# The tests of the expert tiles beyond the 24th: two rounds of a loop, or one chain of nested branches

**Trace summary.** The page is one execution under the profiler, slowest core; times in us unless marked ns, Lnnn a source line. Parts: engine busy times, 40 slices in busy tenths (PEclk is TensorE's granted clock), DMA queues, the critical chain, the costliest instruction groups (busy, mean ns, idle before and its releaser), DMA issues.

```text
span 998.9 us, 17777 instructions
## 1 busy us (share of the span) xinstructions
PE 948.2 (95%) x5896; PEld 815.5 (82%) x5897; DVE 471.6 (47%) x1117; ACT 330.0 (33%) x675; POOL 272.1 (27%) x285
## 2 busy tenths in 40 slices
PE   3599999999999999999999999999899999999993
PEld 3488888888888888888988888978788888888872
DVE  4333378368268258358448538645422422222221
ACT  4455343333343243343243323342322322222220
POOL 3267322222222222231232234230222222222211
PEclk9699999999999999999999999989999999999997
DMA  7921112342342142151241012232311111111101
GB/s 272 383 72 58 48 41 72 59 61 72 60 61 73 58 65 70 59 62 44 86 31 50 24 49 83 85 86 96 128 55 44 36 38 48 37 49 36 50 33 35
DMA packets 31426, 71.64 MB, mean 72 GB/s; under 512 B 5359, under 2 KB 9455, under 8 KB 31184
## 3 DMA queue, kind: packets, MB, share of 16 engines
q1 hardware_dynamic: 22208, 50.39, 19.3%
q0 software_dynamic: 5904, 13.57, 4.5%
q10 hardware_dynamic: 3200, 6.34, 1.9%
HBM read 57.53 MB, written 13.02 MB: 71 GB/s over the span
## 4 chain that ended last, share of the span: by engine, by line
PE 90%; DMA 3%; SPq 1%; issue 1%; ACT 1%; DVE 1%; POOL 0%; ACTq 0%; POOLq 0%; DVEq 0%
PE bank L1298 26%; PE bank L1284 26%; PE bank L1483 14%; PE bank L1355 13%; PE bank L1269 3%; PE bank L1245 2%; PE bank L1494 2%; DMA q_in<-q_t 2%; PE bank L1344 1%; PE bank L1255 1%; DMA token_lists<-token,slot 1%; SPq L374 0%; SPq L378 0%; PE bank L1320 0%; SPq L356 0%
## 5 line engine op out<-in xcount | busy, mean ns | idle before, releaser
L587 POOL TENSOR_TENSOR g_lo<-g_raw,g_hi 128x384 fp32r<-128x384 f32 x128 | 131.3, 1026 | 420.8 <-ACT g_hi L779 382.7
L742 ACT ACTIVATE g_raw<-bank 128x384 f32<-128x384 f32 x128 | 62.9, 491 | 361.5 <-PE bank L1284 351.0
L1284 PE MATMUL bank<-x_hi,w_hi 128*128 128x384 f32 x512 | 176.3, 344 | 0.0
L1284 PE MATMUL bank<-x_hi,w_lo 128*128 128x384 f32 x512 | 173.3, 338 | 0.0
L1284 PE MATMUL bank<-x_lo,w_hi 128*128 128x384 f32 x512 | 172.2, 336 | 0.0
L1298 PE MATMUL bank<-w_hi,g_hi 128*128 128x512 f32 x384 | 156.5, 408 | 2.2 <-POOL g_lo L587 2.2
L913 DVE SCALAR_TENSOR_TENSOR g_raw<-g_raw,bank 128x384 f32<-128x384 f32 x128 | 70.7, 552 | 186.2 <-ACT g_raw L742 184.5
L1298 PE MATMUL bank<-w_hi,g_lo 128*128 128x512 f32 x384 | 151.3, 394 | 0.0
L1298 PE MATMUL bank<-w_lo,g_hi 128*128 128x512 f32 x384 | 151.1, 393 | 0.0
L925 DVE CUSTOM_DVE_ANT_0 products<-y_sb,wg_rows 128x512 f32<-128x512 f32 x168 | 142.7, 849 | 4.5
L1284 PEld LDWEIGHTS bank<-x_hi,w_hi 128*128 128x128 f32 x512 | 96.6, 189 | 6.1
(11 more groups left out here) (169 smaller groups left out, 1191.5 us busy)
## 6 DMA issues: line engine op xcount, KB each, us to landing
k_in<-k_ctx SPq DMA_DIRECT2D x32, 384.0 KB, 4.6
v_in<-v_ctx SPq DMA_DIRECT2D x30, 384.0 KB, 3.2
w_raw<-w SPq DMA_DIRECT2D x8, 1024.0 KB, 5.5
token_rows<-y_sb ACTq DMA_DIRECT2D x8, 774.0 KB
q_in<-q_t SPq DMA_DIRECT2D x30, 192.0 KB, 3.6
w_raw<-w_in SPq DMA_DIRECT2D x4, 1024.0 KB, 9.1
w_raw<-w_out SPq DMA_DIRECT2D x4, 1024.0 KB, 10.3
wg_rows<-w_gate_t SPq DMA_DIRECT2D x1, 2048.0 KB, 15.2
```

Source lines behind the costliest of these rows:

```text
L587: eng.tensor_tensor(g_lo[:, f % 2, :], g_raw[:, f % 2, :], g_hi[:, f % 2, :].bitcast(F32), ALU.subtract).then_inc(g_split, 1)
L742: eng.activation(g_raw[:, f % 2, :], h_bank[f % 2][:, 0:BLOCK], ACT.Tanh, scale=0.5)\
L1284: mm = eng.matmul(h_bank[f % 2][:, 0:BLOCK], a, b, start=(k == 0 and n == 0), stop=(k == KC - 1 and n == 2))
```

**Starting point.**

| | us |
|---|---|
| median of 3 runs | 997.91 |
| lowest, highest | 995.35, 999.04 |
| span of the profiled execution | 998.9 |
| TensorE busy (share of the span) | 948.2 (95%) |
| VectorE busy | 471.6 (47%) |
| ScalarE busy | 330.0 (33%) |
| GpSimd busy | 272.1 (27%) |

**Reference program.**

```python
def _moe2_ref(x, modality_id, w_gate, modality_bias, w1, w2):     # x: 3072 x 512
    logits = x @ w_gate + modality_bias[modality_id]
    e_idx = np.argmax(logits, axis=1)
    ...
    for e in range(E):                                            # 8 experts
        mask = e_idx == e
        ...
        h = np.maximum(x[mask] @ w1[e], 0.0)                      # 512 -> 1024
        out[mask] = gate_w[mask, None] * (h @ w2[e])              # 1024 -> 512
    return out
```

**Change tried.** The loop over the tiles from 24 on becomes Python recursion: the code of tiles 24 to 30 stands one after the other, with constant tile numbers, and the code of tile j + 1 stands inside the last test of tile j. Where a tile's last test is false, the branch leaves everything behind it; the stages that are one behind stand outside the test of their own turn, but inside that of the tile before.

```diff
             n = eng.value_load(totals[0:1, 0:1], min_val=TILES, max_val=MAX_TILES)
-            with eng.Fori(TILES, TILES + EXPERTS, QUAD) as j:
-                for i in range(QUAD):
-
-                    with eng.If(j + (i - 1) < n):
-                        for behind, run in groupby(stages, key=lambda stage: stage[0]):
-                            if behind:
-                                for _, stage_of in run:
-                                    stage_of(j + (i - behind), i - behind)
-                                continue
-                            with eng.If(j + i < n):
-                                for _, stage_of in run:
-                                    stage_of(j + i, i)
+            runs = [(behind, [stage_of for _, stage_of in run]) for behind, run in groupby(stages, key=lambda s: s[0])]
+
+            def tile_there(j, stage_list, then=None):
+                if j < MAX_TILES:
+                    with eng.If(n > j):
+                        for stage_of in stage_list:
+                            stage_of(j, j)
+                        if then is not None:
+                            then()
+
+            def from_tile(j):
+                for k, (behind, stage_list) in enumerate(runs):
+                    if behind:
+                        for stage_of in stage_list:
+                            stage_of(j - behind, j - behind)
+                    else:
+                        tile_there(j, stage_list, (lambda: from_tile(j + 1)) if k == len(runs) - 1 else None)
+
+            from_tile(TILES)
```

**Forecast.** Instruction fetches after jumps, not arithmetic, bound the end. Scatter issued at 985.4 us, landing 3.0 later at 988.4, then one fetch of about 2.5, gives 990 to 991.5; predicted 990.5 us, range 986.5 to 995.

**Outcome.**

| | before | after |
|---|---|---|
| median, us | 998.47 (4 runs) | 986.97 (4 runs) |
| lowest, highest | 995.35, 1000.03 | 984.91, 988.20 |
| span of the profiled execution (its own time after: 988.20) | 998.9 | 986.6 |
| TensorE busy | 948.2 | 950.9 |

The account below looks back on a forecast made before the run.

Parts of the forecast that it names:

- the 12.5 us behind the last scatter: End of the span, up to 998.9 us: no arithmetic, filled by single code fetches after jumps, about 2.5 us apart.
- the count of six jumps at 2.5 us each: Loop exit after tile 24: about six TensorE jumps removed, 15 us, not all of it shortening the span.
- one more fetch of 2.5 us: Leaving the block after the scatter lands at 988.4 us: one code fetch stays, ending at 990 to 991.5.
- a few tenths: Tile 24: constant indices and waits remove scalar work; TensorE's issue wait there is only 0.36 us.
- The way to no gain: Fetches belong to program closing or remaining jumps, and longer unrolled code adds one or two at tile 24 and exit: about 1000 us.

**Why the prediction was right, and where it was wrong.**

**The main cause.** The kernel before spent its last ten microseconds on VectorE's jumps over turns that don't exist. After its last scaling, at 983.74 us, VectorE still had to leave the loop of tests: six tests of 0.056 us each, from 984.4 to 998.3. Four jumps over a turn took 2.3 to 2.6 us each, the loop's back jump 3.4 us, and only the two jumps at the end of a round were short, 0.2 us. All others were out of the loop by 988.7. The change leaves everything by one branch, which takes VectorE 2.8 us beside the scatter's landing, and the stretch from the last scaling to the end fell from 15.2 to 5.6 us. With the chain on VectorE alone that stretch was 5.9 us and the kernel took 989.46 us against 997.49; with the chain on TensorE alone it stayed at 15.0 us and the kernel took 996.74 against 998.08.

**Right: where the time was, and of what kind.** The forecast read the 12.5 us behind the last scatter as empty of arithmetic and filled by fetches of code after jumps, one about every 2.5 us. The measured cause is of that kind. With the loop and all its tests kept, but VectorE's turn cut from 92 instructions to about 20, the six tests took 1.7 us instead of 13.9, the back jump included. So the price was in the length of VectorE's code, not in the test, in the back jump as such or in the number of tests. That the time goes into fetching code is read from the packets, one or two behind each dear jump. Whether the length of the turn or that of the whole loop decides was not separated.

The Trainium skill, page "Runtime: NRT & Kernel Launch", section "Instruction fetch mechanics", says that a taken branch whose target is outside the code held makes a DMA fetch necessary before the engine goes on, and that TensorE holds four times as much code as most other engines. The trace agrees in kind: packets of an instruction queue stood 2.3 to 2.6 us apart, each about 0.6 us behind a test of VectorE. The page's sizes of the store were not measured here.

**Wrong: the engine.** The forecast gave the jumps to TensorE, because its bodies are the largest (about 150 instructions a turn against VectorE's 92). That step failed. TensorE does pay for two jumps, 3.4 us each, but its queue makes the first of them while the last products still run; the four tests of the second round of the loop take 0.2 us each. It was out of the loop at 988.7 us. With the chain on TensorE alone the kernel gained 1.3 us. That the forecast time came so near is luck in part: the count of six jumps at 2.5 us each, 15 us, was made for TensorE, which has two dear ones of 3.4 us, and it happens to lie near VectorE's four and the back jump, 13.3 us together. Once the last engine's jumps are gone, the scatter sets the end, whoever's they were. The profile before held the answer: the branch records of each engine show who tests last. The forecast looked only at the chain of waits, which stops at the last scatter, and at the DMA view. That view names no engine, but it names the queue: the lone packets are q14's of 8 KB, and behind TensorE's dear jumps come packets of q8 of 16 KB.

**Mis-sized: what stays at the end.** The forecast put the scatter's landing at 3.0 us and one more fetch of 2.5 us behind it. Measured from the start of the last scatter to the end of the span it was 3.95 us: 3.5 of landing and 0.45 of the rest. The fetches left ran beside the landing, not behind it: VectorE's exit, by its one dear branch, was over at 983.9 us and the landing at 986.15. That is 1.5 us of the gap between the forecast 990.5 and the measured 986.97.

**Mis-sized: tile 24.** It was put at a few tenths; the profiles show 1.1 us. TensorE's wait for issue, 0.36 us before its first product of tile 24, is gone, and the 24 products behind it took 5.62 us where they had taken 5.88. Its wait for the split hidden rows in front of the last product fell from 1.5 to 1.1 us, as the time for issue there fell from 0.54 to 0.12. These are the lines of the chain before:

```profile
963.35 5.88 PE bank L1355 x24
...
977.15 0.54 issue
```

and after:

```profile
961.49 5.62 PE bank L1362 x24
...
975.02 0.12 issue
```

The wait for issue of 0.35 to 0.39 us, and the 5.88 us behind it, stood in all four kernels in which TensorE kept the loop and in none of the four in which its code was unrolled.

**What isn't the change.** Up to tile 24 the code is the same. Yet TensorE reached the row transposes of its last turns at 952.5 to 957.3 us in the profiles of eight kernels, before, after and six variants of the tests (955.9 before, 954.4 after). A part of it is waits of 0 to 2.7 us for gathered rows between 600 and 760 us. The 1.5 us that the profile after is ahead there is within that scatter. The tail and tile 24 are 10.7 of the 11.5 us between the medians.

**The way to no gain** did not come about: the fetches were not those of the program's end, and no fetch was added that could be seen in the time: the tail of 5.6 us is the scatter's. Unrolled code in which every turn had its own test did bring such a loss: 995.10 us, since there each of TensorE's jumps over a turn cost 3.3 to 3.8 us and TensorE became the last engine.

**What to carry to other kernels.**

Where a profile ends in time without arithmetic, read the branch records of each engine before naming the culprit: the engine that ends last may be a small one whose optional code is long, not the one with the most code. Tests that fail one after another should be nested, so that one branch leaves them all, and rare long bodies (here the weight split) weigh on every test that jumps over them. Unrolling alone isn't the cure: without the nesting it kept 14.5 of the 15.2 us of the tail, then as TensorE's jumps. The DMA view by queue helps as well: a packet's queue and size told VectorE's jumps from TensorE's here.

**What the runs showed of the hardware.**

- A false test costs little in itself; the jump costs where the code is long. TensorE: 0.2 us over one wait, 3.3 to 3.8 us over an unrolled turn of some 150 instructions. VectorE: 0.2 to 0.4 us from test to test over about 20 instructions; over 92 instructions 2.3 to 2.6 us in four jumps of six, but 0.2 us in the two that end a round of the loop. So the length of the code that is skipped doesn't settle the price by itself.
- A back jump can be the dearest. VectorE's, over its four turns of 92 instructions, took 3.4 us, and 0.35 us with turns of about 20. TensorE's took 0.2 us over four turns of some 150.
- A second pass over the same loop was cheap on TensorE (four jumps of 0.2 us, after two of 3.4) and on ScalarE (74 instructions a turn: one jump of 2.5 us in the first round, from 978.6 to 981.1 us and so hidden, then none over 0.3), but not on VectorE (three jumps of 2.3 to 2.6 us). GpSimd (some 20 instructions a turn) took 1.8 us for six tests. Why the second round stays dear on VectorE was not tried. The smaller store for code that the page of the Trainium skill named above gives to engines other than TensorE isn't enough to explain it: 512 instructions by that page, where VectorE's four turns are about 370.
- TensorE's queue began a dear jump about 4 us before the arithmetic in front of it had ended (979.7 against 983.6 in the kernel before, 977.6 against 981.5 with the chain on all engines but TensorE), so a jump is partly hidden on an engine whose queue runs ahead.
- Each dear jump of TensorE was followed, 0.6 to 1.4 us after its start, by a packet of 16 KB of instruction queue q8; in the kernel before each of VectorE's by one of 8 KB of q14, the back jump by two. A packet isn't yet a stall: one followed VectorE's last jump at 998.3 us too, which took 0.2 us.
